# VectorE's SBUF-only operations taken out of attention's steps, k laid out with its sinks, two later steps for a sum and a ranking

### What is the reference?

```python
# q, k, v: (4, 8, 768, 64); n_sink 4, window 128
scores = scale * np.matmul(q, k.transpose(0, 1, 3, 2))
keep = (pos[None, :] < n_sink) | ((rel >= 0) & (rel < window))
a = softmax(np.where(keep, scores, -1e9))          # along keys, sum + 1e-9
x = np.matmul(a, v)                                # -> 3072 x 512

logits = x @ w_gate + modality_bias[modality_id]   # 8 experts
e_idx = np.argmax(logits, axis=1)
gate_w = softmax(logits)[np.arange(N), e_idx]
for e in range(8):                                 # 512 -> 1024 -> 512
    out[mask] = gate_w[mask, None] * (np.maximum(x[mask] @ w1[e], 0.0) @ w2[e])

h = out @ w_in                                     # 512 -> 2048 -> 512
result = (h * (1.0 / (1.0 + np.exp(-1.702 * h)))) @ w_out
```

### Which lines change?

The diff leaves out waits that count two splits a head instead of three. The host lays k out with its sink keys behind each block, so a slot holds 768 + 792 columns, and a head's k is split by two operations in place of four. The operations that make constants (`tri`, `ones`, `from_end`, `lower`, and zeros in `seen`) go from DVE's steps to POOL, after its fifth head. `index_open` takes three of its four operations at one step, two of them from PSUM. A batch's sum over heads moves two steps later, for all batches but the last; the early ranking on PE moves from step 43 to 46 of the last batch, and what DVE does with its result from step 45 to 48 (`HT`).

```diff
-    B, H, D, _, S = qkT.shape
+    B, H, D, QK = qkT.shape
+    S = vT.shape[-1]
     DM = H * D
...
-        qk_raw = place("qk_raw", [P, SLOT, 2, S], at=ZS)
+        qk_raw = place("qk_raw", [P, SLOT, QK], at=ZS)
         vT_sb = place("vT_sb", [P, 2, S])
...
-                            sp.wait_ge(qk_split, (b + 1) * (3 * H) + 3 * (h - SLOT))
+                            sp.wait_ge(qk_split, SPLITS * ((b + 1) * H + h - SLOT))
                             load_qk(b + 1, h)
                     if isinstance(r, int):
-                        sp.wait_ge(qk_split, 3 * (B * H - 1))
+                        sp.wait_ge(qk_split, SPLITS * (B * H - 1))
                     else:
...
-                raw_q, raw_k = qk_raw[:, slot, 0, :], qk_raw[:, slot, 1, :]
-                hi, lo = (k[:, slot].rearrange("p (t n) -> p t n", n=SEG) for k in (k_hi, k_lo))
-                blocks_k = raw_k.rearrange("p (t n) -> p t n", n=P)
-                sinks_k = raw_k[:, 0:SINKS].rearrange("p (o n) -> p o n", o=1).broadcast_to([P, QT, SINKS])
+                raw_q, raw_k = qk_raw[:, slot, 0:S], qk_raw[:, slot, S:QK]
                 pool.tensor_copy(q_st[:, slot, :], raw_q).then_inc(qk_rounded, 1)
-                pool.tensor_copy(hi[:, :, 0:P], blocks_k).then_inc(qk_rounded, 1)
-                pool.tensor_copy(hi[:, :, P:SEG], sinks_k).then_inc(qk_rounded, 1)
-                pool.wait_ge(qk_rounded, g * 3)
+                pool.tensor_copy(k_hi[:, slot, :], raw_k).then_inc(qk_rounded, 1)
+                pool.wait_ge(qk_rounded, g * 2)
                 pool.tensor_tensor(q_st[D:P, slot, :], raw_q[D:P], q_st[D:P, slot, :].bitcast(F32), ALU.subtract)\
                     .then_inc(qk_split, 1)
-                pool.wait_ge(qk_split, g * 3 - 2)
-                pool.tensor_tensor(lo[:, :, 0:P], blocks_k, hi[:, :, 0:P].bitcast(F32), ALU.subtract)\
-                    .then_inc(qk_split, 1)
-                pool.tensor_tensor(lo[:, :, P:SEG], sinks_k, hi[:, :, P:SEG].bitcast(F32), ALU.subtract)\
+                pool.wait_ge(qk_split, g * 2 - 1)
+                pool.tensor_tensor(k_lo[:, slot, :], raw_k, k_hi[:, slot, :].bitcast(F32), ALU.subtract)\
                     .then_inc(qk_split, 1)
...
+
+            def make_consts():
+
+                pool.tensor_copy(tri[:], tri_f[:]).then_inc(consts_copied, 1)
+                pool.tensor_copy(ones[:], ones_f[:]).then_inc(consts_copied, 1)
+                pool.tensor_scalar(from_end[:], iota_row[:, 0:E], -1.0, float(E), ALU.mult, ALU.add)\
+                    .then_inc(consts_copied, 1)
+                then(pool.memset(lower[:], 1.0))
+                pool.affine_select(out=lower[:], in_=lower[:], compare_op=ALU.is_gt, fill=0.0, base=0,
+                                   pattern=[[1, E], [-1, E]], channel_multiplier=0).then_inc(consts_copied, 1)
+                pool.wait_ge(consts_copied, 4)
             def open_logits():
...
+                then(pool.tensor_scalar(seen[:, QT:PRE:QT, :], row(from_end[:], [P, B - 2, E]), 0.0, None, ALU.mult))
             def split_open(j):
...
-            between = {9: make_biases, 11: open_logits, 12: open_ties, 13: open_chain, 16: open_choice,
+            between = {5: make_consts, 9: make_biases, 11: open_logits, 12: open_ties, 13: open_chain, 16: open_choice,
                        18: open_marks, 25: open_rows}
...
             pool.wait_ge(onehot_ready, 1)
-            pool.wait_ge(seen_cleared, 1)
             hot = onehot[:, 0:PRE, :].bitcast(F32).rearrange("p (b t) e -> p t b e", b=B - 1)
...
-                    pe.wait_ge(first_split, 3)
+                    pe.wait_ge(first_split, SPLITS)
                 elif i == 0:
-                    pe.wait_ge(qk_split, b * (3 * H) + 3 * h)
+                    pe.wait_ge(qk_split, SPLITS * (b * H + h))
                 pe.wait_ge(scores_masked, b * HT + (n - 2 + AHEAD))
...
-                pe.wait_ge(consts_copied, 1)
+                pe.wait_ge(consts_copied, 4)
                 pe.wait_ge(vw_moved, 2 * B * PAIRS)
...
-                raw_q, raw_k = qk_raw[:, 0, 0, :], qk_raw[:, 0, 1, :]
-                hi, lo = (k[:, 0].rearrange("p (t n) -> p t n", n=SEG) for k in (k_hi, k_lo))
-                blocks_k = raw_k.rearrange("p (t n) -> p t n", n=P)
-                sinks_k = raw_k[:, 0:SINKS].rearrange("p (o n) -> p o n", o=1).broadcast_to([P, QT, SINKS])
+                raw_q, raw_k = qk_raw[:, 0, 0:S], qk_raw[:, 0, S:QK]
                 dve.tensor_copy(q_st[:, 0, :], raw_q).then_inc(first_rounded, 1)
-                dve.tensor_copy(hi[:, :, 0:P], blocks_k).then_inc(first_rounded, 1)
-                dve.tensor_copy(hi[:, :, P:SEG], sinks_k).then_inc(first_rounded, 1)
-                dve.wait_ge(first_rounded, 3)
+                dve.tensor_copy(k_hi[:, 0, :], raw_k).then_inc(first_rounded, 1)
+                dve.wait_ge(first_rounded, 2)
                 dve.tensor_tensor(q_st[D:P, 0, :], raw_q[D:P], q_st[D:P, 0, :].bitcast(F32), ALU.subtract)\
                    .then_inc(first_split, 1)
-                dve.tensor_tensor(lo[:, :, 0:P], blocks_k, hi[:, :, 0:P].bitcast(F32), ALU.subtract)\
-                   .then_inc(first_split, 1)
-                dve.tensor_tensor(lo[:, :, P:SEG], sinks_k, hi[:, :, P:SEG].bitcast(F32), ALU.subtract)\
+                dve.tensor_tensor(k_lo[:, 0, :], raw_k, k_hi[:, 0, :].bitcast(F32), ALU.subtract)\
                    .then_inc(first_split, 1)
...
                                                 in1=rank_cnt[:, tiles], op0=ALU.mult, op1=ALU.add)
-
-            def make_consts(n):
-
-                if n == 36:
-                    dve.tensor_copy(tri[:], tri_f[:])
-                if n == 37:
-                    dve.tensor_copy(ones[:], ones_f[:]).then_inc(consts_copied, 1)
-                if n == 38:
-                    then(dve.tensor_scalar(from_end[:], iota_row[:, 0:E], -1.0, float(E), ALU.mult, ALU.add))
             def choose_open(n):
...
                     dve.wait_ge(open_ranked, 1)
+                    dve.wait_ge(consts_copied, 4)
                     then(dve.scalar_tensor_tensor(out=o_rank[:], in0=ranks, scalar=1.0, in1=o_hot[:].bitcast(F32),
...
+                found = psum[:, VW_ps, OPEN_INV:OPEN_INV + 3 * OPEN]
                 if n == OPEN_INV_STEP + 4:
                     dve.wait_ge(open_inverted, 1)
-                    then(dve.tensor_copy(open_inv[:].rearrange("p k s -> p (k s)"),
-                                         psum[:, VW_ps, OPEN_INV:OPEN_INV + 3 * OPEN]))
+                    then(dve.tensor_copy(open_inv[:].rearrange("p k s -> p (k s)"), found))
                 if n == OPEN_INV_STEP + 5:
-                    then(dve.tensor_scalar(open_token[:], open_inv[:, 0, :], -1.0, 0.0, ALU.add, ALU.max))
-                if n == OPEN_INV_STEP + 6:
-                    then(dve.tensor_copy(open_gather[:], open_token[:]))
-                if n == OPEN_INV_STEP + 7:
-                    dve.tensor_tensor(open_gates[:], open_inv[:, 1, :], open_inv[:, 2, :], ALU.add)\
+                    dve.tensor_scalar(open_token[:], found[:, 0:OPEN], -1.0, 0.0, ALU.add, ALU.max)
+                    dve.tensor_scalar(open_gather[:], found[:, 0:OPEN], -1.0, 0.0, ALU.add, ALU.max)
+                    dve.tensor_tensor(open_gates[:], found[:, OPEN:2 * OPEN], open_inv[:, 2, :], ALU.add)\
                        .then_inc(open_indexed, 1)
             def route_early(n):
-                if n == 30:
-                    dve.tensor_scalar(seen[:, QT:PRE:QT, :], row(from_end[:], [P, B - 2, E]), 0.0, None, ALU.mult)\
-                       .then_inc(seen_cleared, 1)
                 if n == 34:
                     dve.tensor_reduce(lead[:, pre], tied[:, pre, :], AX.X, ALU.max).then_inc(lead_found, 1)
-                if n == 31:
-                    then(dve.tensor_tensor(lower[:], e_col, e_row, ALU.is_gt))
                 if n == 42:
                     make_gates(pre, 1)
-                if n == 45:
+                if n == HT:
                     take_ranks(pre, psum[:, VW_ps, 0:PRE * E].rearrange("p (t e) -> p t e", e=E), 1)
...
                         scale_head(b, h - 1)
-                if n == HT + PV_LAG and b < B - 1:
-                    add_heads(b, H)
+                if b and n == PV_LAG + 2:
+                    add_heads(b - 1, H)
                     dve.sem_inc(logits_added, 1)
-                if b == 0:
-                    make_consts(n)
                 if b == 1:
...
+    blocks = k.transpose(0, 1, 3, 2).reshape(B, H, D, S // P, P)
+    sinks = np.broadcast_to(blocks[:, :, :, 0:1, 0:int(inputs["n_sink"])], (B, H, D, S // P, int(inputs["n_sink"])))
+    keys = np.concatenate([blocks, sinks], axis=4)
     arrays = {
-        "qkT": np.ascontiguousarray(np.stack([q.transpose(0, 1, 3, 2), k.transpose(0, 1, 3, 2)], axis=3)),
+        "qkT": np.concatenate([q.transpose(0, 1, 3, 2), keys.reshape(B, H, D, -1)], axis=3),
         "vT": np.ascontiguousarray(v.transpose(0, 1, 3, 2)),
```

(11 more changed lines are left out.)

### What did one profiled run look like?

How to read it: one execution, slowest core, us unless ns; L and a number is a source line. 1 busy time by engine, 2 the same in 40 slices (tenths; PEclk the granted TensorE clock), 3 DMA queues, 4 the chain that set the end, 5 groups by cost and what they waited for, 6 DMA issues and landing times.

```text
span 1102.0 us, 18596 instructions
## 1 busy us (share of the span) xinstructions
PE 1090.4 (99%) x5883; PEld 932.3 (85%) x5884; DVE 434.9 (39%) x1112; ACT 385.5 (35%) x798; POOL 347.3 (32%) x484
## 2 busy tenths in 40 slices
PE   9999999999999999999999999999999999999998
PEld 9999999988888888888888888888888888888887
DVE  5666666679321234122364223222323222222222
ACT  3666667754222133222353222222222222222222
POOL 8899999852466212121120001001001001000100
PEclk9999999999999999999999999999999999999999
DMA  9998899415731133121041001001000001000101
GB/s 217 234 257 202 226 233 245 128 49 181 265 126 38 57 106 132 38 84 40 29 181 58 20 1 48 20 8 42 25 10 38 19 19 38 0 0 0 39 1 39
DMA packets 59700, 96.27 MB, mean 87 GB/s; under 512 B 8192, under 2 KB 33024, under 8 KB 59648
## 3 DMA queue, kind: packets, MB, share of 16 engines
q1 hardware_dynamic: 53888, 76.75, 25.0%
q0 software_dynamic: 5760, 18.89, 5.0%
HBM read 76.21 MB, written 19.41 MB: 87 GB/s over the span
## 4 chain that ended last, share of the span: by engine, by line
PE 94%; DVE 2%; issue 2%; ACT 2%; DVEq 0%; POOL 0%; ACTq 0%; POOLq 0%
PE psum L1264 8%; PE psum L1262 8%; PE psum L1263 8%; PE psum L1255 8%; PE psum L1254 8%; PE psum L1253 8%; PE psum L968 5%; PE psum L1193 4%; PE psum L1162 4%; PE psum L1199 4%; PE psum L1196 4%; PE psum L1166 4%; PE psum L1170 4%; PE psum L943 3%; PE psum L1181 2%; PE psum L931 2%
## 5 line engine op out<-in xcount | busy, mean ns | idle before, releaser
L2048 DVE TENSOR_TENSOR g<-psum,g 128x512 f32<-128x512 f32 x96 | 66.3, 691 | 292.2 <-ACT g L1483 292.2
L1483 ACT ACTIVATE g<-psum 128x512 f32<-128x512 f32 x96 | 57.3, 598 | 305.4 <-PE psum L1255 304.6
L1262 PE MATMUL psum<-w_hi,gT_hi 128*128 128x512 f32 x384 | 151.4, 394 | 0.0
L900 POOL DMA_INDIRECT out<-o_out,out_rows x20 | 21.5, 1074 | 409.3 <-ACT o_out L1503 404.7
L1264 PE MATMUL psum<-w_hi,gT_lo 128*128 128x512 f32 x384 | 149.6, 390 | 0.0
L1263 PE MATMUL psum<-w_lo,gT_hi 128*128 128x512 f32 x384 | 149.6, 390 | 0.0
L1255 PE MATMUL psum<-x2T,win_lo 128*128 (+1 forms) x384 | 149.6, 389 | 0.0
L1253 PE MATMUL psum<-x2T,win_hi 128*128 (+1 forms) x384 | 149.6, 389 | 0.0
L1254 PE MATMUL psum<-x2T,win_hi 128*128 (+1 forms) x384 | 149.4, 389 | 0.0
L968 PE MATMUL psum<-v_sb,pT 128*128 128x73 f32 x704 | 106.2, 270 | 3.2 <-DVE pT L1773 1.6
L1761 DVE CUSTOM_DVE_ANT_0 s_msk<-psum,mask_sb 128x260 f32<-128x260 f32 (+1 forms) x192 | 75.1, 403 | 68.8 <-PE psum L932 37.6
(11 more groups left out here) (313 smaller groups left out, 1884.9 us busy)
## 6 DMA issues: line engine op xcount, KB each, us to landing
qk_raw<-qkT SPq DMA_DIRECT2D x64, 384.0 KB, 7.5
stage<-w SPq DMA_DIRECT2D x12, 1024.0 KB, 7.0
x<-y_rows SPq DMA_DIRECT2D x24, 256.5 KB, 2.6
vT_sb<-vT SPq DMA_DIRECT2D x16, 384.0 KB, 5.1
v_sb<-vP SPq DMA_DIRECT2D x16, 384.0 KB
x_rows<-x_sb SPq DMA_DIRECT2D x16, 384.0 KB, 3.3
win_raw<-w SPq DMA_DIRECT2D x16, 256.0 KB, 4.3
win_raw<-w_in SPq DMA_DIRECT2D x16, 256.0 KB, 5.3
```

The lines of the kernel that those rows point to most:

```text
L1262: pe.matmul(psum[:, OB[t], :], gh, hi, start=(f == 0), stop=False)
L2048: dve.tensor_tensor(g32[:, f % 2, :], psum[:, FB[f % 2], :], g32[:, f % 2, :], ALU.mult)\
```

### How long did it take before?

| | before |
|---|---|
| time, median of 3 runs | 1104.45 us (1104.09 to 1106.42) |
| profiled execution | 1103.77 us, span 1102.0 us |
| PE busy | 1090.4 us, 99% of the span |
| PE weight loads busy | 932.3 us |
| DVE busy | 434.9 us |
| ACT busy | 385.5 us |
| POOL busy | 347.3 us |
| granted TensorE clock | full in every slice |

### What happened to the run time?

New time over old: 0.9951, so close to no change.

| | before | after |
|---|---|---|
| time, median of 6 runs each | 1104.82 us (1104.09 to 1107.67) | 1100.05 us (1099.12 to 1100.73) |
| ratio, 95% interval | | 0.9951 (0.9938 to 0.9964) |
| profiled execution | 1103.77 us, span 1102.0 | 1099.36 us, span 1097.6 |

The account below looks back on a forecast made before the run. PE, busy 99% of the span, was taken to bound the kernel, so only its waits in attention count: 1.7 + 1.8 + 0.2 = 3.7 us, giving 1100.8 us, between 1098.3 and 1103.2 us.

Parts of the forecast that it names:

- The ranking: Step 43 of the last batch: PE stands 1.67 us for POOL's counts in `seen`; three steps later they are there, 1.7 us gained.
- The sums over heads: In attention, the sums delay a masking by 1.0 us in all, of which PE feels perhaps 0.2 us.
- DVE's small operations on SBUF: Three places in the first, third and last batch where these operations take far too long: 0.6 us each, 1.8 us by estimate.
- POOL's two operations fewer a head: POOL's splits in attention: 13.5 us of work dropped, but PE never waited for them, so nothing gained directly.
- That the gain would reach the end whole: Behind attention: PE hardly stops there and routing work starts earlier, so attention's gain should reach the end whole.
- The other side: Later ranks load attention's dense end, delay POOL's rows, and PE runs out of expert work: 1107 us; slower given 0.06.

### Why was the prediction right, and which of its sizes were off?

The forecast was 1100.8 us and the time 1100.05: the change brought 4.8 us (4.0 to 6.9 by the ratio), where the sum was 3.7. The main cause was named first in it: PE stood 1.67 us at the early ranking, waiting for POOL's counts, and moving the ranking three steps later removed that wait. Putting the ranking's step back into the changed kernel raised the ratio to the kernel before from 0.9951 to 0.9977, 2.9 us (about 1.1 to 4.7, an estimate from the two intervals), roughly half of the gain; moving the ranking alone took off 3.1 us (1.7 to 4.5). That the total came so near is in part luck: two terms were too small and one was put at nothing, while some 0.8 us of attention's gain was lost again behind attention.

- **The ranking, put at 1.7 us from PE's idle time of 1.67 us: the right cause, too small.** Without the wait one head was shorter by 2.5 us: 2.0 us around the stand, and 0.5 where DVE took the ranks, of which 0.4 came back in the next head. That leaves 2.1 us, and executions at a mean clock of 1.000 differ by as much, 1104.85 us before and 1102.89 with the ranking alone moved. Why the stand cost 0.4 us more than its length is not shown. The rest of the 3.1 us, about 1 us, goes with the clock: beside this run the kernel before had a mean clock of 0.997 or less in 12 of 29 executions, with a median of 1106.84 us, 2.0 us over those at 1.000. Behind a stand of PE of 2.15 us, in the kernel with only the sums over heads moved, the profile shows the granted clock at 0.50 (1.2 GHz) for some 7 us, worth 2.2 us; the profile of the kernel before, with a stand of 1.67 us, has it at 1.00 throughout and so didn't show that risk. A mean clock of 0.997 or less came in 49 of 106 executions of the six kernels in which PE stood 1.5 to 2.2 us near there, and in 0 of 14 of the two in which it stood at most 1.2 us there (the change, and the ranking alone). So falls of that length came only in kernels with such a stand, and not in each execution of them; what decides is not shown. The Trainium skill, TensorE: Matmul & The Clock Gate, section What's actually happening, has the clock pass at half or full rate by how busy PE has been. The profiles agree with the levels, 0.50 and 1.00.
- **The sums over heads, put at 0.2 us: mis-sized.** They were worth 0.43, 0.42 and 0.40 us in the changed kernel, and 0.43, 0.43 and 0.42 when they alone were moved. The estimate took the masking's own wait for the sum. The cost came from the sum itself, 0.83 us on DVE in the one step that also finishes and scales a head. The waits from 0 to 270 us before had it in this row, 0.4 us a time, which the kernel after does not have:

```profile
PEld psum L931 <- DVE negmax L1761: 1.2, 3, 0.4
```

- **DVE's small operations on SBUF, put at 1.8 us: right within the whole change, for the cause given.** Taking them out brought 0.6, 0.5 and 0.75 us at the three places. But changed alone they measured nothing clear (ratio 0.9993), since 1.0 of the 1.76 us gained was lost at the next two waits for POOL, for the biases and for the counts.
- **POOL's two operations fewer a head, put at nothing since PE never waited for the splits: the step that failed.** Without the new layout of k, and so with the old splits, the rest of the change measured 0.9974 in place of 0.9951, 2.5 us less gain. POOL works through its splits nearly without a pause, and adds the biases behind them; once attention's steps were 2.6 us earlier, DVE stood 2.79 us for those biases and PE 1.54 us, and 4 of 12 executions had a mean clock of 0.997 or less. With the layout POOL has added them at 213.0 us, 3.3 us before DVE uses them.
- **That the gain would reach the end whole: nearly.** The lead of 5.2 us at the end of attention was 4.4 at the end. Of it 0.6 us went at one place, where PE, now earlier, waited for a gathered tile (0.56 us at 302.69 us), which the kernel before didn't have to.
- **The other side**, ranks taken later starving the experts' layers, didn't come: POOL's wait for DVE's rows of the early ranking shrank from 9.3 to 7.2 us.

Not settled: the 0.2 us lost at heads 13 and 14, what brings the shorter clock losses (a mean of 0.998 in 4 of the 6 executions of the kernel after; one such fall, in the changed kernel with the old splits, came between 265 and 269 us without a wait of PE), and how the 2 us or so beside the ranking divide, since the parts overlap and single ratios are known to some 1.3 us only.

### What carries over to other kernels?

A wait of 1.7 us of TensorE in a dense stretch can be worth more than its length: look at the mean granted clock of every execution, not only at the profiled one. An engine that is "ahead" is ahead by a margin that each saved microsecond elsewhere eats: before counting gains, list what waits for it next, and shorten its work in the same change. A long operation should not share a step with the ones that already fill it.

### What did the runs show of the hardware?

While POOL worked, the same small operation of DVE between SBUF and SBUF took very different times. `lower`, 64 columns, took 1190, 1540, 737 and 220 ns in four kernels in which its code was the same, `tri`, 128 columns, 620, 221, 1710 and 876 ns. The three longer ones of `lower`, and `tri` with its 1710 ns, each ended 0.08 or 0.09 us after the POOL instruction that was under way. The length of `lower` reached PE: against the kernel before, with its 1190 ns, the head behind it gained 0.8 us where `lower` took 220 ns and 0.25 us where it took 737, and lost 0.35 us where it took 1540. The kernel before, in its timeline:

```profile
213.06 1.82 POOL L656 TENSOR_TENSOR q_st<-qk_raw,q_st 64x768 fp32r<-64x768 f32 x1
...
213.78 1.19 DVE L1740 TENSOR_TENSOR lower<-iota_row 128x64 f32<-128x64 f32 x1
...
214.97 1.81 POOL L659 TENSOR_TENSOR k_lo<-qk_raw,k_hi 128x768 fp32r<-128x768 f32 x1
```

POOL's subtraction ends at 214.88 us and DVE's operation at 214.97. With an operand in PSUM `open_token`, two columns, took 153 ns in place of 1429, in the middle of a subtraction of POOL that ran from 144.83 to 146.70 us. The sum over heads, a reduction from SBUF, took 0.83 us in both kernels. The Trainium skill, SBUF — State Buffer, section Who interferes with whom, says this as a rule: GpSimd and DVE share one pair of ports. DVE's copies, casts and scalar operations can take the pair, which whoever comes first holds for the whole instruction; an operation with two SBUF inputs contends with GpSimd's reads, and a reduction never contends. The traces agree, and they add the price in a pipeline: 0.5 to 0.75 us of attention at each of three places with up to three or four such operations, of two to 128 columns.
